# VectorE makes six of the weight casts of the first chunk in ScalarE's place

**Trace summary.** How to read it: one execution, slowest core, us unless ns; L and a number is a source line. 1 busy time by engine, 2 the same in 40 slices (tenths; PEclk the granted TensorE clock), 3 DMA queues, 4 the chain that set the end, 5 groups by cost and what they waited for, 6 DMA issues and landing times. The chain is left out here.

```text
span 860.4 us, 13236 instructions
## 1 busy us (share of the span) xinstructions
PE 842.4 (98%) x5020; PEld 717.4 (83%) x5020; DVE 407.1 (47%) x618; ACT 409.3 (48%) x864; POOL 316.4 (37%) x513
## 2 busy tenths in 40 slices
PE   8899999999999999999999999999999999999998
PEld 5889877887778777788887788988898888899886
DVE  5575444334443444422111547566565555654554
ACT  5676433334333333323534566576553554644533
POOL 5574245304452055405846477846030005000000
PEclk9999999999999999999999999999999999999999
DMA  9763112202112111023213375353462332622401
GB/s 301 238 195 111 39 53 72 72 19 83 53 53 77 63 53 39 2 74 121 70 46 131 129 293 178 121 194 138 168 235 86 117 141 86 223 107 86 172 1 73
DMA packets 32318, 97.12 MB, mean 113 GB/s; under 512 B 2944, under 2 KB 5888, under 8 KB 29184
## 3 DMA queue, kind: packets, MB, share of 16 engines
q1 hardware_dynamic: 32256, 96.28, 32.1%
HBM read 72.16 MB, written 24.12 MB: 112 GB/s over the span
## 5 line engine op out<-in xcount | busy, mean ns | idle before, releaser
L648 PE MATMUL y_ps<-g_both,w_down 128*128 128x512 f32 (+1 forms) x960 | 213.1, 370 | 0.2 <-DVE g_both L1143 0.2
L697 PE MATMUL h_ps<-xc,mixed 128*128 128x384 f32 x1008 | 204.5, 338 | 6.3 <-ACT h L930 3.1
L697 PEld LDWEIGHTS h_ps<-xc,mixed 128*128 128x128 f32 x1008 | 180.5, 188 | 23.7 <-issue 7.2
L648 PEld LDWEIGHTS y_ps<-g_both,w_down 128*128 128x128 f32 x960 | 167.3, 188 | 32.2 <-issue 2.8
L631 PE MATMUL h_ps<-x_hi,w_up 128*128 128x512 f32 (+1 forms) x640 | 186.2, 375 | 0.0
L440 POOL COPY probsT<-probs 32x128 f32<-32x128 f32 x336 | 110.1, 328 | 174.8 <-DVE probs L1078 93.2
L718 PE MATMUL y_ps<-w_down,g 128*128 128x512 f32 x576 | 155.9, 394 | 0.2 <-DVE g L1212 0.2
L1143 DVE TENSOR_TENSOR g_both<-g_raw,g_both 128x512 fp32r<-128x512 f32 (+1 forms) x80 | 57.5, 718 | 168.5 <-ACT g_both L853 168.4
L631 PEld LDWEIGHTS h_ps<-x_hi,w_up 128*128 128x128 f32 x640 | 115.1, 190 | 22.1 <-issue 2.8
L631 PE MATMUL h_ps<-x_lo,w_up 128*128 128x512 f32 (+1 forms) x320 | 118.4, 370 | 0.0
L844 ACT ACTIVATE g_raw<-h_ps 128x512 f32<-128x512 f32 (+1 forms) x80 | 43.9, 548 | 156.0 <-PE h_ps L631 155.6
(11 more groups left out here) (92 smaller groups left out, 780.4 us busy)
## 6 DMA issues: line engine op xcount, KB each, us to landing
mixed<-mixed_w SPq DMA_DIRECT2D x16, 1792.0 KB, 7.4
mixed_w<-mixed SPq DMA_DIRECT2D x8, 1792.0 KB, 6.7
qk_sb<-qk SPq DMA_DIRECT2D x36, 288.0 KB, 3.7
v_sb<-values SPq DMA_DIRECT2D x36, 256.0 KB, 2.7
w_raw<-w_in SPq DMA_DIRECT2D x32, 256.0 KB, 5.3
w_raw<-w_out SPq DMA_DIRECT2D x32, 256.0 KB, 3.4
x<-layer_out SPq DMA_DIRECT2D x3, 1536.0 KB, 11.7
layer_out<-y_out SPq DMA_DIRECT2D x4, 1024.0 KB, 5.2
```

Of the source, the lines that this page charges most:

```text
L648: mm = pe.matmul(y_ps[m // 2][:, m % 2, 0:width], w_down[:, j, w, cols], g_both[:, r, g, 0:width], start=j == 0 and a == 0, stop=j == FT - ...
L697: mm = pe.matmul(h_ps[:, e % 2, 0:HALF], mixed[q % 2][:, e, w, kt], xc[:, e, x, kt], start=e in OPENS and kt == 0 and a == 0, stop=kt == K ...
```

**Starting point.**

- median of 3 runs: 862.33 us (861.4 to 862.7)
- profiled execution, its own time: 862.47 us
- span in the profile: 860.4 us
- mean granted clock of TensorE: 0.998
- busy: TensorE, VectorE, ScalarE, GpSimd: 98%, 47%, 48%, 37%
- busy from 43 to 49 us: the same four: 5.65, 4.96, 4.90, 5.66 of 6.00 us
- ScalarE's casts of layer-1 weights (L809): 28, median 614 ns, from 18.0 to 75.3 us

**Reference program.**

```python
x = attention(q, k, v)                        # scores, window mask, softmax, values
h = x @ moe_w_in
x = np.maximum(0.01 * h, h) @ moe_w_out       # layer 1
h = x @ moe2_w_in
out = (h * np.cos(h)) @ moe2_w_out            # layer 2
```

**Modification.** Of the raw weight halves from number 8 on, every fourth (11, 15, 19, 23, 27 and 31) is cast by VectorE and not by ScalarE. VectorE does it at the end of steps 1, 3, 5, 7, 9 and 11 of the first chunk, behind that step's hidden_lo. GpSimd waits for the count of the engine that made the high part.

```diff
+def on_dve(u):
+
+    return u < ON_DVE or (u >= 2 * EARLY and u % 4 == 3)
...
-                if u < ON_DVE:
-                    pool.wait_ge(w_hi_first, u + 1)
+                if on_dve(u):
+                    pool.wait_ge(w_hi_first, sum(on_dve(k) for k in range(u + 1)))
                 else:
-                    pool.wait_ge(w_hi_done, u - ON_DVE + 1)
+                    pool.wait_ge(w_hi_done, sum(not on_dve(k) for k in range(u + 1)))
...
                     if is_first(n) and j + EARLY < FT:
-                        split_half(2 * (j + EARLY))
-                        split_half(2 * (j + EARLY) + 1)
+                        for u in (2 * (j + EARLY), 2 * (j + EARLY) + 1):
+                            if not on_dve(u):
+                                split_half(u)
...
                             hidden_lo(m, i)
+                    if is_first(n) and j + EARLY < FT:
+                        for u in (2 * (j + EARLY), 2 * (j + EARLY) + 1):
+                            if on_dve(u):
+                                split_half(u)
...
             def split_half(u):
                 t, half = ORDER[u]
-                dve.wait_ge(w_raw_in[u], 16)
-                dve.tensor_copy((w_up, w_down)[half][:, t, 0, :], w_raw[:, u, :]).then_inc(w_hi_first, 1)
+                dve.wait_ge(w_raw_in[u % WSTAGES], 16 * (u // WSTAGES + 1))
+                dve.tensor_copy((w_up, w_down)[half][:, t, 0, :], w_raw[:, u % WSTAGES, :]).then_inc(w_hi_first, 1)
```

**Forecast.** The prediction took a nearly always busy TensorE, waiting at every third step of the first chunk for VectorE's mask, as the bound. Its terms summed to 1.4 to 4.7 us; taking 2.6 gave 864.9 us, range 862.6 to 867.4.

**Effect.** About level: a run takes 0.41% more time than it did.

The changed kernel takes 866.19 us (median of 6 runs, 865.96 to 866.92) beside 862.66 us for the kernel before in the same measurement: a ratio of 1.0041, with an interval of 1.0031 to 1.0051, or 3.5 us more.

The account below looks back on a forecast made before the run.

Parts of the forecast that it names:

- What bounds the chunk: First chunk: TensorE nearly always busy, waiting at every third step for VectorE's masked scores (0.35 us idle), not for ScalarE.
- ScalarE's relief: Six casts taken off ScalarE, whose time ends in waits for TensorE's transposes: credited with nothing.
- The cast's own length: Each of the six casts put on VectorE, right behind hidden_lo, was taken to last 0.694 us.
- Steps 3 and 9: First chunk, cast on the path to the mask TensorE awaits: at least 0.69 us each, perhaps about 2.0 each.
- The larger bound: About 2.0 us each if GpSimd's subtraction, held up by the cast, holds up the normalisation for another 1.28 us.
- Step 5: First chunk: a cast waiting for GpSimd delays mask and transposes, 0.7 us; if the cast goes first, nothing is lost.
- Step 7: First chunk: the cast behind hidden_lo has room there, so no loss was counted.
- Steps 1 and 11: First chunk: the casts behind hidden_lo have room there, so no loss was counted.
- The sum: Losses in the first chunk together: 1.4 to 4.7 us, of which 2.6 was taken.
- The other side named: GpSimd starts later, the normalisation runs about 0.95 us shorter and pays for two casts; time stays at 862.3 us.

**Why the prediction was right, and where its terms were off.**

**The cause.** The kernel became 3.5 us slower because the cast on VectorE pushes an operation that stood ahead of GpSimd's subtraction behind it, mainly in the two steps (3 and 9) where TensorE already waited for VectorE's mask. The inversion's first operation, on 128x4 elements, went from 0.17 to 1.25 us, the mask came 1.3 us later, and TensorE stood for 1.65 us and not 0.35, in each of two steps. With GpSimd's subtractions cut from 512 to 32 columns and all six casts left on VectorE, the same stretch of the chunk took 35.95 us, as it did without the casts (35.96); and a reduction of 0.41 us added on VectorE at the place of each cast, with all casts left on ScalarE, cost 2.48 us there, as against 2.60 when VectorE made only the two casts of steps 3 and 9. Those two steps make 2.62 us of the loss; the other 0.86 us come from the cast of step 5, which itself waited for GpSimd, and from step 7, where GpSimd's subtractions waited for the cast and came later.

**What bounds the chunk: right.** The prediction had TensorE stopped by VectorE's mask at every third step, and by nothing of ScalarE's. TensorE's waits for the mask rose from 3.9 to 6.9 us, and no other of its waits in the chunk changed.

**ScalarE's relief: right at nothing.** With ScalarE's six casts cut to 8 columns and VectorE left alone, the stretch between the transposes of steps 3 and 12 took 37.54 us, and 37.56 before. The saved time went into a longer wait for the transposes, 1.46 us and not 1.04.

**The cast's own length: too large.** The prediction took 0.694 us, a mean of casts that partly waited for GpSimd. Two of those three (0.76 and 0.91 us) stood beside work of GpSimd. Alone the cast took 0.41 to 0.42 us. An element-wise operation with two inputs of 128x256 took 0.43, for half the columns. The Trainium skill, in "VectorE: DVE Perf Modes", section "Mode 2×_2P", says that a copy with one source in SBUF passes two elements a cycle, in float32 too, while an operation with two tensors can't; these two durations agree.

**Steps 3 and 9: between the two bounds.** Forecast were 0.69 us each, or about 2.0 if GpSimd held up the normalisation once more; measured were 1.29 and 1.33. The larger bound had the right price, one more subtraction of 1.28 us on the way to the mask, but reached it by another order and added the cast's length to it. GpSimd's subtraction was hardly held up by the cast (1.34 us and not 1.28), and it was the tiny inversion that was caught behind it, for 1.08 us (1.25 - 0.17). The normalisation was caught again, but for as long as before (1.52 us, and 1.64 before), so one extra wait remained. The cast's own length was hidden: GpSimd's first subtraction began 0.56 us after hidden_lo (VectorE's low part of the hidden tile), and 0.57 before; the normalisation now ended 0.55 us behind the second subtraction, and 0.54 behind the first one before. The Trainium skill, in "SBUF — State Buffer", section "SBUF: two separate sides", calls the port pair that the two engines share an exclusive lock, taken for the whole instruction by whichever starts first of a GpSimd operation and an operation of VectorE that needs the pair; the trace agrees, with 1.25 us for 128x4 elements that end at 44.86, beside a subtraction that ends at 44.84.

**Step 5: right in kind, too large.** Forecast were 0.7 us if the cast waits for GpSimd. It did wait (1.50 us), but the transposes came only 0.27 us later. The prediction had the cast run its whole 0.69 us behind the end of GpSimd's subtraction; it ended 0.28 us behind it (53.07 and 52.79 us), which is 0.41 of the 0.43 us between forecast and measurement. That is read from the rows. The reduction of 0.41 us at the same place, which didn't wait, left the step as before (6.17 us).

**Step 7: wrong.** The prediction gave it room, and it cost 0.59 us. What was not followed is that GpSimd's subtraction of that weight now waits for the cast: it moved from 60.14 to 62.84 us and so into the inversion (0.82 us), and the subtraction behind it into hidden_lo (1.51 us and not 0.42). The mask then came late enough for TensorE to wait 0.43 us. This order is read from the rows and was not tried by itself; with the reductions on VectorE and all casts left on ScalarE, where those subtractions don't wait for VectorE, the step took 6.17 us, as before (6.18). Steps 1 and 11 cost nothing, as forecast: 7.67 us from the transposes ahead of step 3 to those of step 3, and 7.71 before; 5.21 us from step 11 to step 12 in both.

**The sum.** Forecast were 2.6 us, to 864.9; the terms as measured give 1.29 + 0.27 + 0.59 + 1.33 = 3.48 us, and the measured change is 3.5. The 2.6 was a pick between bounds and not a sum of steps; that steps 3 and 9 alone come to 2.62 us is chance. The range held although step 7 stood at nothing, because the upper bounds of steps 3, 5 and 9 were too high. The remark that TensorE doesn't regain the loss held: from the last transposes of the chunk to the end both kernels need 783.8 us. The other side named, that a later GpSimd would let the normalisation escape its wait, did not come about: it took 1.52 us.

**What to carry to other kernels.**

An operation moved to an engine that is half idle still costs where that engine's next result is waited for: find the operation behind the place of insertion, and see whose work it will now meet. Where an operation of VectorE is one of those that wait for GpSimd, price a shift in their order by the duration of GpSimd's operation (here 1.28 us), not by that of the one that is moved (0.42 us). And follow the dependence forward: GpSimd's work that hangs on the moved operation moves too, and meets others.

**What the runs showed of the hardware that was not expected.**

Which operations of VectorE wait for GpSimd is not a matter of size: of those on 128x4 elements the addition of a constant took 1.25 us beside a subtraction, and the reciprocal 0.18 us at 44.90, inside the next subtraction (44.80 to 46.08). The reduction of 0.41 us and the mask and copies that read PSUM kept their durations beside GpSimd as well. Those that waited ended a little behind the subtraction, less than their own length: the inversion 0.02 us (0.17 alone), the cast of step 5 0.28 us (0.42 alone), the normalisation 0.55 us (0.69 alone). The normalisation also came ahead of the subtraction that was next in GpSimd's list: that one, shown from 46.04 us, took 1.72 us and not 1.28.
